# Complex linear attention and two MLPs: early factor sums without a transpose, other orders on four engines, constant products in TensorE's gaps

## The edit

The log of the decay, `lnrho`, is written twice side by side into `Dn` in chunks 1 to 4, and the block sums come out of TensorE already transposed (`Dn` as the stationary operand, the span matrix as the moving one); ScalarE writes their exponentials straight into `DT`, which has two buffers now. In later chunks the block sums are issued after slot 2 instead of slot 3, and ScalarE does the end decays ahead of the others and the signs last. SyncE issues the store and the phase carry ahead of the load of q and k, and the first load of x in chunk 2. ScalarE's orders in the prologue and in the early chunks are changed. TensorE gets 3 + 14 + 14 products of constants that nobody reads, gated by events of the chunk. The two squares become one instruction. The core of the diff:

```diff
             def chunk(n):                                   # SyncE
-                if n - 1 == LAST[0]:
-                    sp.wait_ge(s_wlo, KT3)
-                    mlp1_load(0)
...
-                if n + 2 <= NC:
-                    load_qk((n + 1) // CPB, (n + 1) % CPB, n + 2)
                 if n + 2 <= NC:
                     carry_phase(n + 1)
                 store(n - 1, n)
+                if n == LAST[0]:
+                    sp.wait_ge(s_wlo, KT3)
+                    mlp1_load(0)
                 if n + 2 <= NC:
+                    load_qk((n + 1) // CPB, (n + 1) % CPB, n + 2)
                     load_v((n + 1) // CPB, (n + 1) % CPB, n + 2)
...
                 pool.wait_ge(s_wst[i % 2], 16 * (i // 2 + 1))
+                if i == 1:
+                    pool.wait_ge(ev["theta"], 1)
...
             def block_decays(n):                            # ScalarE
-                act.wait_ge(ev["pD"], n)
+                if n <= PLAIN:
...
+                    for i in range(2):
+                        act.wait_ge(ev["pDT"], 2 * n - 1 + i)
+                        act.activation(DT[:, n % 2, 4 * i:4 * i + 4, :], D_DIRECT[i], ACT.Exp)\
+                            .then_inc(ev["DTev"], 1)
+                    return
+                act.wait_ge(ev["pD"], n - PLAIN)
...
                 if nxt:                                     # ScalarE, chunk
+                    end_decays(n + 1)
+                    decays(n + 1)
                     signs(n + 1)
-                    decays(n + 1)
-                    end_decays(n + 1)
...
             def early_chunk(n):                             # ScalarE
                 inverse(n + 1)
+                end_decays(n + 1)
                 decays(n + 1)
-                end_decays(n + 1)
-                signs(n + 1)
                 block_decays(n + 1)
                 angle(n + 1)
-                squares(n + 2)
+                signs(n + 1)
                 if n == EARLY:
                     split_x(0)
-                far_halves(n)
+                squares(n + 2)
+                works(n, 4)
+                if n < EARLY:
+                    far_halves(n)
+                    far_quarters(n)
+                sines(n + 1)
+                works(n, 5)
+                if n == EARLY:
+                    far_halves(n)
+                    far_quarters(n)
+                else:
+                    own_quarters(n)
...
             inverse(1)                                      # ScalarE, prologue
             act.wait_ge(s_init, 5)
+            angle(1)
+            signs(1)
+            log_tables()
             decays(1)
-            signs(1)
-            angle(1)
+            end_decays(1)
+            block_decays(1)
+            trig_tables()
             squares(2)
+            real_size(2)
             sines(1)
             log_tables()
-            block_decays(1)
-            real_size(2)
             log_size(2)
+            magnitudes(2)
+            corrections(2)
             evac_Q(1)
             evac_K(1)
-            magnitudes(2)
-            corrections(2)
-            end_decays(1)
...
             def early_chunk(n):                             # VectorE
-                evac_D(n)
                 near_queries(n, (1, 2, 3))
...
+                if n == EARLY:
+                    own_quarters(n)
                 msq(n + 2)
+                rotate(n + 1)
...
-                rotate(n + 1)
+                decay_state(n)
+                state(n)
                 capped(n + 2)
+                k_end(n + 1)
                 denominator(n + 2)
                 log_gates(n + 2)
-                decay_state(n)
-                state(n)
-                k_end(n + 1)
                 rotate_end(n + 1)
...
             def block_sums(n):                              # TensorE
                 if n <= PLAIN:
-                    pe.wait_ge(ev["expD"], n - 1)
-                    nc.tensor.matmul(D_SUMS(n), spans_in, lnrho[:, :], start=True, stop=True).then_inc(ev["pD"], 1)
+                    pe.wait_ge(ev["lnrho"], n)
+                    pe.wait_ge(ev["DTev"], 2 * (n - 1))
+                    pe.wait_ge(ev["QTev"], 2 * (n - 1))
+                    for i in range(2):
+                        for h in range(4 * i, 4 * i + 4):
+                            ins = nc.tensor.matmul(D_DIRECT[i][:, h - 4 * i, :], Dn[:, h, :], spans_in,
+                                                   start=True, stop=True)
+                        ins.then_inc(ev["pDT"], 1)
                     return
...
-                works(n, 2, 3)                              # TensorE, chunk
+                works(n, 2)
                 if nxt:
                     block_sums(n + 1)
-                works(n, 4)
+                works(n, 3, 4)
...
+            def keep_awake(count):
+                for i in range(count):
+                    nc.tensor.matmul(banks[4][:, 0:3 * P], run_sum, sums_r[:, 0:3 * P], start=True, stop=True)
...
                 phase_sums(n + 1)                           # TensorE, early_chunk
+                if n < EARLY:
+                    pe.wait_ge(ev["expG"], n + 1)
+                    keep_awake(6)
+                    pe.wait_ge(ev["thw"], n + 1)
+                    keep_awake(4)
+                    pe.wait_ge(ev["kG"], n + 1)
+                    keep_awake(4)
                 works(n, 4, 5)
                 outputs(n)
```

More of the change, by code:

```diff
@@ L205, in build @@
         v_sb = A("v_sb", [P, VS, HD])
-        t1, t2, t3, t4, t6, thw = (A(n, [P, HD]) for n in ("t1", "t2", "t3", "t4", "t6", "thw"))
+        t3, t4, t6, thw = (A(n, [P, HD]) for n in ("t3", "t4", "t6", "thw"))
+        t12 = A("t12", [P, 2, HD])
+        t1, t2 = t12[:, 0, :], t12[:, 1, :]
         phase_base = A("phase_base", [P, HD])
@@ L220, in build @@
         QX, KX = A("QX", [KR, H, 6 * QT]), A("KX", [KR, H, 3 * QT])
-        DT = A("DT", [KR, H, ND])
+        DT = A("DT", [KR, 2, H, ND])
         near_sb = A("near_sb", [P, H, QT])
@@ L283, in build @@
                                       for early, late in ((4, 0), (5, 1), (7, 1)))
-        D_SUMS = lambda n: banks[6 if n <= PLAIN else 1][0:ND, 0:HD]
+        D_SUMS = lambda n: banks[1][0:ND, 0:HD]
+        D_DIRECT = [banks[i][0:KR, 0:4 * ND].rearrange("p (h c) -> p h c", h=4) for i in (6, 1)]
         q_chunk = QN[:, :, :, 0:QT]
@@ L293, in build, with factors @@
         FAR, LATE = 3 * QT, slice(384, 512)
-        def factors(kind, i, q):
-            x = DT[:, :, COLUMNS[kind, i]].rearrange("p h (q b a) -> p h q b a", q=q, a=1)
+        def factors(n, kind, i, q):
+            x = DT[:, n % 2, :, COLUMNS[kind, i]].rearrange("p h (q b a) -> p h q b a", q=q, a=1)
             return bc(x, [KR, H, q, x.shape[3], BLK])
@@ L568, in squares @@
                 act.wait_ge(ev["lnm"], n - 1)
-                act.activation(t1[:, :], re_sb, ACT.Square).then_inc(ev["sq"], 1)
                 act.wait_ge(ev["theta"], n - 1)
-                act.activation(t2[:, :], im_sb, ACT.Square).then_inc(ev["sq"], 1)
+                act.activation(t12[:, :, :], gates_sb[:, :, :], ACT.Square).then_inc(ev["sq"], 1)
             def real_size(n):
@@ L584, in log_size @@
                 act.wait_ge(ev["msq"], n)
-                act.activation(t3[:, :], t1[:, :], ACT.Ln).then_inc(ev["lnm"], 1)
+                act.activation(t3[:, :], t1, ACT.Ln).then_inc(ev["lnm"], 1)
             def magnitudes(n):
                 act.wait_ge(ev["lnm"], n)
-                act.wait_ge(ev["pD"], n - 1)
+                act.wait_ge(ev["lnrho"], n - 1)
+                act.wait_ge(ev["pD"], max(n - 1 - PLAIN, 0))
                 act.activation(t5[:, :], t3[:, :], ACT.Exp, scale=-0.5).then_inc(ev["einv"], 1)
@@ L634, in block_decays @@
             def block_decays(n):
-                act.wait_ge(ev["pD"], n)
+                if n <= PLAIN:
+                    act.wait_ge(ev["scX"], 4 * max(n - 2, 0))
+                    act.wait_ge(ev["scF"], taken(max(n - 2, 0)))
+                    act.wait_ge(ev["sdec"], decayed(max(n - 2, 0)))
+                    for i in range(2):
[4 more added lines that the diff above has]
+                act.wait_ge(ev["pD"], n - PLAIN)
                 act.wait_ge(ev["pDT"], n - 1)
@@ L644, in signs, with trig_tables @@
                 act.activation(t3[:, :], re_sb, ACT.Sign, bias=tiny[:, :]).then_inc(ev["sign"], 1)
+            def trig_tables():
+                act.preload_act_table_set("trig_and_small")
             def angle(n):
-                act.preload_act_table_set("trig_and_small")
+                trig_tables()
                 act.wait_ge(ev["ratio"], n)
-                act.activation(t2[:, :], t2[:, :], ACT.Arctan).then_inc(ev["atan"], 1)
+                act.activation(t2, t2, ACT.Arctan).then_inc(ev["atan"], 1)
             def sines(n):
@@ L682, in evac_D @@
             def evac_D(n):
-                act.wait_ge(ev["scX"], 4 * (n - 1))
-                act.wait_ge(ev["scF"], taken(n - 1))
```

(82 more changed lines are left out.)

## The computation

```python
# attention: B=4, H=8, S=768, D=48
mag = np.sqrt(a_re**2 + a_im**2)
scale = np.minimum(mag, 0.999) / (mag + 1e-6)
a_re_n, a_im_n = a_re * scale, a_im * scale
for t in range(S):
    ar, ai = a_re_n[:, :, t, :, None], a_im_n[:, :, t, :, None]
    kv = np.einsum('bhd,bhe->bhde', k[:, :, t], v[:, :, t])
    S_re, S_im = ar * S_re - ai * S_im + kv, ar * S_im + ai * S_re
    y[:, :, t] = np.einsum('bhd,bhde->bhe', q[:, :, t], S_re)
x = y.transpose(0, 2, 1, 3).reshape(B * S, H * D)       # 3072 x 384
x = np.maximum(x @ w_in, 0)**2 @ w_out                  # MLP 1, d_ff 2048
g = x @ w_gate                                          # MLP 2, d_ff 1536
out = (g / (1 + np.exp(-g)) * (x @ w_val)) @ w_out2
```

## Where the time went without the edit

| | |
|---|---|
| median of 3 runs | 1174.24 us (1172.27 to 1174.45) |
| profiled execution | 1175.07 us, span 1173.1 us |
| TensorE busy | 1094.3 us (93%) |
| VectorE busy | 674.6 us (58%) |
| ScalarE busy | 663.5 us (57%) |
| GpSimd busy | 282.1 us (24%) |
| mean granted TensorE clock | 0.972 of full speed |

### Profiler output for the unedited kernel

How to read it: one execution, slowest core, us unless ns; L and a number is a source line. 1 busy time by engine, 2 the same in 40 slices (tenths; PEclk the granted TensorE clock), 3 DMA queues, 4 the chain that set the end, 5 groups by cost and what they waited for, 6 DMA issues and landing times.

```text
span 1173.1 us, 24563 instructions
## 1 busy us (share of the span) xinstructions
PE 1094.3 (93%) x9864; PEld 993.5 (85%) x9864; DVE 674.6 (58%) x1015; ACT 663.5 (57%) x1334; POOL 282.1 (24%) x301
## 2 busy tenths in 40 slices
PE   3548889999999999999999999999999999999998
PEld 2338788899999899988999998898888888888887
DVE  5867988898897988888987012442222222122222
ACT  6777898898888888888875445422212112112211
POOL 2003333444444434443444453000000000000000
PEclk8766999999999999999999999999999999999999
DMA  3422222122221221221120132300000000000000
GB/s 131 136 84 69 68 63 67 44 74 63 63 64 54 62 63 45 73 65 54 61 63 22 41 122 94 109 27 28 28 1 27 27 27 27 1 28 1 27 1 27
DMA packets 42896, 62.54 MB, mean 53 GB/s; under 512 B 3872, under 2 KB 36256, under 8 KB 42400
## 3 DMA queue, kind: packets, MB, share of 16 engines
q1 hardware_dynamic: 42784, 60.97, 16.6%
HBM read 46.77 MB, written 14.16 MB: 52 GB/s over the span
## 4 chain that ended last, share of the span: by engine, by line
PE 70%; ACT 11%; DVE 10%; issue 6%; DMA 2%; SPq 0%; POOL 0%; DVEq 0%; POOLq 0%; ACTq 0%
PE bank L1540 8%; PE bank L1541 8%; PE bank L1539 8%; PE bank L1563 4%; PE bank L1559 4%; PE bank L1561 4%; PE bank L1443 4%; PE bank L1445 4%; PE bank L1444 4%; PE bank L1463 4%; PE bank L1467 3%; PE bank L1465 3%; ACT L647 2%; PE bank L1364 2%; PE bank L1308 1%
## 5 line engine op out<-in xcount | busy, mean ns | idle before, releaser
L1259 DVE TENSOR_TENSOR prod<-bank,silu 128x512 f32<-128x512 f32 x72 | 49.8, 691 | 291.5 <-PE bank L1541 282.3
L554 POOL CAST ghi<-rg 128x384 fp32r<-128x384 f32 (+1 forms) x144 | 100.4, 697 | 395.4 <-ACT rg L746 395.1
L898 ACT ACTIVATE silu<-bank 128x512 f32<-128x512 f32 x60 | 35.9, 598 | 269.6 <-PE bank L1541 269.6
L556 POOL TENSOR_TENSOR glo<-rg,ghi 128x384 fp32r<-128x384 f32 (+1 forms) x144 | 173.0, 1201 | 11.5
L1443 PE MATMUL bank<-xhi,win_hi 128*128 128x384 f32 (+1 forms) x432 | 142.3, 329 | 9.5 <-DVE xlo L1137 6.8
L1463 PE MATMUL bank<-ghi,wout_hi 128*128 128x384 f32 (+1 forms) x432 | 139.6, 323 | 1.8 <-POOL glo L556 0.8
L1445 PE MATMUL bank<-xhi,win_lo 128*128 128x384 f32 (+1 forms) x432 | 138.5, 321 | 0.0
L1444 PE MATMUL bank<-xlo,win_hi 128*128 128x384 f32 (+1 forms) x432 | 138.3, 320 | 0.0
L1467 PE MATMUL bank<-ghi,wout_lo 128*128 128x384 f32 (+1 forms) x432 | 137.7, 319 | 0.0
L1465 PE MATMUL bank<-glo,wout_hi 128*128 128x384 f32 (+1 forms) x432 | 137.5, 318 | 0.0
L743 ACT ACTIVATE rg<-bank 128x384 f32<-128x384 f32 (+1 forms) x144 | 65.1, 452 | 66.4 <-PE bank L1445 65.3
(11 more groups left out here) (150 smaller groups left out, 2588.1 us busy)
## 6 DMA issues: line engine op xcount, KB each, us to landing
gates_sb<-in_gates SPq DMA_DIRECT2D x48, 192.0 KB, 2.5
qk_sb<-in_qk SPq DMA_DIRECT2D x24, 384.0 KB, 3.0
v_sb<-in_v SPq DMA_DIRECT2D x24, 192.0 KB, 2.5
xT_scratch<-yT SPq DMA_DIRECT2D x48, 96.0 KB, 2.0
x<-y1T_scratch SPq DMA_DIRECT2D x6, 768.0 KB, 4.8
out<-o_sb SPq DMA_DIRECT2D x5, 768.0 KB, 3.5
xin<-xT_scratch SPq DMA_DIRECT2D x6, 576.0 KB, 4.1
y1T_scratch<-y1s SPq DMA_DIRECT2D x6, 576.0 KB, 3.7
```

The source lines that it names most:

```text
L554: pool.tensor_copy(ghi[:, g, 0:t], rg[:, j % 2, 0:t]).then_inc(mlp1["hi"], 1)
L556: pool.tensor_tensor(glo[:, g, 0:t], rg[:, j % 2, 0:t], ghi[:, g, 0:t].bitcast(F32), ALU.subtract)\
```

## Expected

Ahead of about 150 us a serial chain through ScalarE, VectorE and gate loads was taken to bound the kernel, afterwards TensorE's own waits. Gains of 7 + 1 + 2.5 + 5 + 5.5 = 21 us gave 1153 us, range 1143 to 1166.

## Measured

The edit saved 1.8% of the run time.

The changed kernel takes 1152.88 us (median of 4 runs, 1150.09 to 1153.55), the kernel before 1174.35 us beside it: a ratio of 0.9816, 95% interval 0.9802 to 0.9829, or 21.5 us less. The profiled execution of the changed kernel took 1150.09 us with a span of 1148.5 us.

What follows compares the result with a forecast made beforehand.

Steps and rivals of the forecast that it cites:

- the early terms: Ahead of chunk 4: gains of 7 us in the prologue, 1 and 2.5 us in chunks 1 and 2, 5 us in chunk 3.
- the late one: Chunks 4 to 24: earlier block sums shorten TensorE's and ScalarE's waits, 5.5 us gained.
- Chunks 4 to 24: Block sums one MLP product group earlier shorten waits of 11.1 and 15.3 us; ScalarE's order keeps part; 5.5 us gained.
- Prologue: Before chunk 1: weight cast waits for theta, ScalarE writes DT early; near queries at about 25 instead of 32.12 us, 7 us.
- Chunks 1 and 2: VectorE's copy goes (about 1.8 us each), against doubled lnrho and a later sign; net 1 and 2.5 us gained.
- The products of constants: In chunks 1 and 2: they raise the clock for the output products; no separate size given.
- Chunk 3: Store ahead of the q/k load, x split ahead of the squares: first ReLU directly follows the squares, 5 us gained.
- The feared loss: In 20 chunks block sums wait 1 us each for end decays, later gates eat the early gain: 1180 us; slower 0.07.

## Looking back

### Why the prediction was right, and which of its terms were not

The forecast was 1153 us as the sum of five terms, 21 us in all; 1152.88 us were measured, 21.5 us less than the kernel before. The main mechanisms were foreseen, but that the total was met to the microsecond is luck: the early terms were counted too high or too low by 2 us and more, the late one at half of its size, and the errors cancelled. The terms are read below from the two profiles, where they add up to 24.5 us, because the profiled execution of the changed kernel is 2.8 us shorter than its median; where the other kept profiles show how far such a reading varies, their range stands beside it.

The main cause of the measured gain is the place of the block sums in chunks 4 to 24. Issued after slot 2 instead of slot 3, they let ScalarE's block decays, and behind them the arctangent, theta and its low part, start one product group sooner, so that TensorE no longer stands still ahead of the phase sums. That move alone in the kernel before gave 1163.12 instead of 1174.58 us; taken out of the changed kernel alone it cost 9.4 us, and TensorE's wait for theta's low part went from 2.7 back to 11.2 us. About 10 of the 21.5 us are this move, some 2 more come with ScalarE's new order behind it, and the rest was gained ahead of chunk 4: some 10 us by subtraction, 12.5 us by the run with both put back (1160.75 instead of 1173.24 us).

- **Chunks 4 to 24, counted 5.5 us: 11.5 us in the profiles.** The mechanism was right and the size was off. The wait of 11.1 us for theta's low part had been read, but half of it was written off, because ScalarE's own order was expected to keep part of the gain. It does so only in the 7 of 20 chunks where an MLP unit begins: there the block decays stand 2.26 us behind the block sums, after the split of x, and nothing is gained. The 13 others gain 0.9 us each in the mean (0.8 us in the chunk shown: phase sums 9.16 instead of 9.94 us after the gate sums). From y of chunk 4 to y of chunk 24 the kernel before took 524.0 us, with the block sums moved alone 515.0 us, the changed kernel 512.5 us. ScalarE's new order of decays adds the smaller part: with the old order put back the kernel took 1154.47 us and these chunks 514.5 us, and TensorE waited 2.4 us for the end decays.
- **Prologue, counted 7 us: 4.5.** The 1.7 us at VectorE's phase operation, which had run beside a weight cast of GpSimd, came as forecast (2.25 us before, 0.55 after). The rest was mis-sized. For the near queries (VectorE's products of the queries with the block factors, where chunk 1 begins) the start was taken from the second part of the group, at 32.12 us; the first began at 31.24 us. And they start at 26.77 us, not at 25: VectorE still does the second weight's low part (2.29 us) and the gates of chunk 2 ahead of them. In another profile with the old early code they start at 30.00 us, in the five others with the new one at 26.46 to 27.90 us, so no pair gives 7 us.
- **Chunks 1 and 2, counted 3.5 us: 1.5.** VectorE's copies left the chain as forecast, but less was gained, and why is not shown. In the profile of the changed kernel, gate sums and block sums of chunk 2 took 5.0 us in the chain (25.45 to 30.47 us), at a mean granted clock of 0.57 of 2.4 GHz, so mostly at the level of 1.2 GHz, and ScalarE stood 2.3 us for the end sums. That holds for this one execution: in the five other profiles with the new early code, the products left out in one of them, these sums took 2.9 us at the full clock and ScalarE stood 1.0 to 1.2 us. From the near queries of chunk 1 to those of chunk 3 the two profiles with the old early code took 44.1 and 42.9 us, the six with the new one 41.3 to 43.3 us: the term is smaller than counted in the mean (0.9 us), and single pairs give anything from a loss of 0.4 to a gain of 2.8 us.
- **The products of constants, counted as help for the output products: nothing.** Left out, the kernel took 1152.16 us. They raised the granted clock (from 31 to 66 us 0.76 to 0.90 of 2.4 GHz in five profiles with them, 0.69 to 0.71 in three without), but in the changed kernel ScalarE's and VectorE's work follows one upon another there. The Trainium skill ("TensorE: Matmul & The Clock Gate", section "What's actually happening") says that the half clock is the state at rest and that activity lifts it. The traces agree with that; that a lifted clock is worth time does not follow from it.
- **Chunk 3, counted 5 us: 7.0 in the profiles.** The split of x ahead of the squares lets the first up product run while the gates are still on their way: from the squares to the first ReLU 0.75 us instead of 5.04. This is the mechanism of the forecast. A further 2.6 us, which it did not have, came behind the ReLU (from it to the evacuation of y 10.42 instead of 13.06 us), of which the output products are the larger part: their groups of four took 0.22 us at a granted clock of 1.00 instead of 0.43 us at 0.50. That part is not sure to come with the change: in two of the five other profiles with the new early code, ScalarE waits 1.9 us for these products again. With the split put back behind the squares the kernel took 1154.26 us, so less than the 4.3 us seen in the trace is lost in the median.
- **The feared loss, block sums waiting 1 us a chunk for the end decays, did not come.** Even with ScalarE's old order TensorE waited 2.4 us in all.

What stays open: how the 10 to 12.5 us ahead of chunk 4 divide. The prologue's reordering, the direct sums and SyncE's order were not run apart, and the shares above are read from profiles.

### What to carry to other kernels

Where an engine is busy 96% of the time and still waits a little in each turn of a loop, its list of waits can be the price list. Here 11.1 us of waiting for one operand, in 15 turns, gave some 10 us when the first step towards it was issued one product group sooner. Follow that operand back to the first step that the waiting engine itself issues (here the block sums, 6 us upstream), and move that. Don't discount such a wait for other engines' order before having looked at each kind of turn in the loop by itself.

### What the runs showed of the hardware

The early clock differs between executions of one program, and so does the time ahead of chunk 4. The four runs of the changed kernel had mean granted clocks of 0.985, 0.982, 0.981 and 0.978 and took 1150.09, 1152.86, 1152.89 and 1153.55 us; the kernel before shows no such order (1176.94 us at 0.978, 1172.88 us at 0.972), so the mean clock alone does not give the time. From the near queries of chunk 4 to the end, the profiles of the changed kernel, of the one without the products and of the one with the split put back took 1052.5, 1053.0 and 1052.7 us: what differs lies ahead. In chunk 3, with the same work, three profiles with a clock of 0.79 to 0.80 show 24.8 to 25.0 us (the changed kernel; ScalarE's old order; both put back), and two with 0.69 and 0.68 show 27.2 and 26.7 us (block sums put back; no products). In the latter ScalarE waits 1.9 us ahead of the evacuation of y for the output products, in the former 0.2. A step of 2 us in this part can't be sized from one profile of each kernel.

A phase operation of VectorE on two SBUF tiles took 2.25 us from 14.40 us on, and 0.55 us once the weight cast of GpSimd had been moved away. GpSimd's time line (start, duration, what) before, then after:

```profile
9.90 2.26 POOL L547 CAST win_hi<-stage 128x2048 fp32r<-128x2048 f32 x1 [7.49 <-DMA stage<-in__w_in]
13.39 2.85 POOL L547 CAST win_hi<-stage 128x2048 fp32r<-128x2048 f32 x1 [1.23 <-DMA stage<-in__w_in]
```

```profile
10.20 1.89 POOL L551 CAST win_hi<-stage 128x2048 fp32r<-128x2048 f32 x1 [7.80 <-DMA stage<-in__w_in]
15.62 1.90 POOL L551 CAST win_hi<-stage 128x2048 fp32r<-128x2048 f32 x1 [3.52 <-DVE theta L1027]
```

VectorE's operation ended at 16.65 us, 0.4 us after the cast (16.24). The Trainium skill ("SBUF — State Buffer", section "SBUF: two separate sides") says that a VectorE operation with two SBUF inputs and a GpSimd operation that reads SBUF exclude each other for the whole instruction. The trace agrees: the short operation did not run at half speed, it ended just behind the cast. The profile of the kernel before with the block sums moved shows it again: there the operation took 1.55 us from 14.31 us on, and ended 0.4 us after the cast (15.45). The cast itself took 2.85 instead of 1.90 us in the kernel before, and this fits the same reading the other way round: it began at 13.39 us, while VectorE's low part of the first weight (two SBUF tiles, 12.19 us, 2.29 us long) ran until 14.48, and it ended 1.76 us after that.
